# Weight differences and operand rounding moved within each half expert

### Which function is being tuned?

```python
def _moe_ref(x, w_gate, w1, w2):            # N=1536, D=512, E=8, F=1024
    P = balanced_softmax(x @ w_gate)
    out = np.zeros((N, D), dtype=np.float32)
    for e in range(E):
        h = np.maximum(x @ w1[e], 0.0)
        ye = h @ w2[e]
        out += P[:, e:e + 1] * ye
    return out
# _moe2_ref: the same with E=4 and given probabilities
...
x = attention(q, k, v)                       # 2 x 8 heads x 768 x 64
x = _moe_ref(x, **moe)
return _moe2_ref(x, **moe2)
```

### Which lines change?

VectorE no longer makes the four differences of the next half at the start of a half, ahead of its first addition. It makes them between its additions near the end of the side products. ScalarE no longer rounds the seven next operands in one block after its last relu, but four of them between the last three relus, and three behind.

```diff
-        def differences(dve, q):
-            dve.wait_ge(w1_in, 16 * (q + 1))
-            at_least(dve, ops_done, HALF_OPS * q)
-            dve.tensor_tensor(t1, b12, b11, ALU.subtract).then_inc(diff_done, 1)
-            dve.wait_ge(diff_done, 4 * q + 1)
-            dve.tensor_tensor(t3, b22, b12, ALU.subtract).then_inc(diff_done, 1)
-            dve.tensor_tensor(t2, b22, t1, ALU.subtract).then_inc(diff_done, 1)
-            dve.wait_ge(diff_done, 4 * q + 3)
-            dve.tensor_tensor(t4, b21, t2, ALU.subtract).then_inc(diff_done, 1)
+        def difference(dve, q, i):
+            if i == 0:
+                dve.wait_ge(w1_in, 16 * (q + 1))
+                at_least(dve, ops_done, HALF_OPS * q)
+                dve.tensor_tensor(t1, b12, b11, ALU.subtract).then_inc(diff_done, 1)
+            elif i == 1:
+                dve.wait_ge(diff_done, 4 * q + 1)
+                dve.tensor_tensor(t3, b22, b12, ALU.subtract).then_inc(diff_done, 1)
+            elif i == 2:
+                dve.wait_ge(diff_done, 4 * q + 2)
+                dve.tensor_tensor(t2, b22, t1, ALU.subtract).then_inc(diff_done, 1)
+            else:
+                dve.wait_ge(diff_done, 4 * q + 3)
+                dve.tensor_tensor(t4, b21, t2, ALU.subtract).then_inc(diff_done, 1)
...
                 keep_u4(act, q, 1)
+                more = not is_last_half(q)
+                if more:
+                    round_w1_op(act, q + 1, P1)
                 relu_c22(act, q, 1)
+                if more:
+                    round_w1_op(act, q + 1, P2)
                 relu_c12(act, q, 1)
+                if more:
+                    round_w1_op(act, q + 1, P6)
+                    round_w1_op(act, q + 1, P7)
                 relu_c21(act, q, 1)
-                if not is_last_half(q):
-                    for i in range(PRODUCTS):
+                if more:
+                    for i in (P5, P3, P4):
                         round_w1_op(act, q + 1, i)
...
         def pass_vector(dve, ph, p, begins=False, ends=False):
             for hf in range(2):
                 q = 2 * p + hf
-                if not is_last_half(q):
-                    differences(dve, q + 1)
+                more = not is_last_half(q)
                 add_c11(dve, q, 0)
...
                 rest_of_quarter(dve, q, 5, 0, 0, 1, c21)
+                if more:
+                    difference(dve, q + 1, 0)
+                    difference(dve, q + 1, 1)
                 add_c22(dve, q, 1)
+                if more:
+                    difference(dve, q + 1, 2)
                 rest_of_quarter(dve, q, 6, 1, 1, 1, c22)
                 rest_of_quarter(dve, q, 7, 1, 1, 0, chain_a[1])
+                if more:
+                    difference(dve, q + 1, 3)
                 add_c21(dve, q, 1)
```

More of the change, by code:

```diff
@@ L1676, in weights @@
                 dve.wait_ge(h_mm, H_TILES + EXTRA)
-                differences(dve, 0)
+                for i in range(4):
+                    difference(dve, 0, i)
             def sums_from(a, b):
```

### What does the profiler show before the change?

How to read it: one execution, slowest core, us unless ns; L and a number is a source line. 1 busy time by engine, 2 the same in 40 slices (tenths; PEclk the granted TensorE clock), 3 DMA queues, 4 the chain that set the end, 5 groups by cost and what they waited for, 6 DMA issues and landing times.

```text
span 1939.6 us, 24828 instructions
## 1 busy us (share of the span) xinstructions
PE 1708.2 (88%) x8423; PEld 1507.6 (78%) x8423; DVE 1019.0 (53%) x1708; ACT 677.9 (35%) x1371; POOL 706.1 (36%) x475
## 2 busy tenths in 40 slices
PE   7999978989988998899899889988988997899899
PEld 5877767878878887788787788877877886788788
DVE  7777375444444444764444444447554447444444
ACT  4555223233323323343333233233433323332332
POOL 3343023442433343343324333433433344334322
PEclk8999989999999999999899999999999998999999
DMA  6343011111121111111111121111112112111120
GB/s 180 109 130 104 35 45 44 62 47 65 43 65 65 43 65 47 63 44 66 44 65 43 65 65 43 65 51 58 44 66 66 43 65 76 65 45 58 51 65 33
DMA packets 70926, 121.13 MB, mean 62 GB/s; under 512 B 5824, under 2 KB 18112, under 8 KB 70848
## 3 DMA queue, kind: packets, MB, share of 16 engines
q1 hardware_dynamic: 69760, 118.02, 18.6%
q10 hardware_dynamic: 1088, 2.10, 0.4%
HBM read 116.96 MB, written 3.15 MB: 62 GB/s over the span
## 4 chain that ended last, share of the span: by engine, by line
issue 40%; PE 24%; POOL 21%; DVE 10%; DMA 3%; ACT 1%; POOLq 0%; ACTq 0%; SPq 0%; DVEq 0%
POOL w_ops L1283 14%; POOL w_lo L1302 7%; PE h_ps L901 3%; PE h_ps L902 3%; PE h_ps L903 3%; DMA stage<-moe_w 3%; PE y_ps L903 2%; PE y_ps L902 2%; PE y_ps L901 2%; DVE stage L1258 2%; PE x_ps L637 1%; PE pt_ps L620 1%; PE s_ps L606 1%; DVE acc L1611 1%; PE s_ps L303 1%
## 5 line engine op out<-in xcount | busy, mean ns | idle before, releaser
L1283 POOL TENSOR_TENSOR w_ops<-stage,w_ops 128x512 fp32r<-128x512 f32 x176 | 244.1, 1397 | 633.4 <-ACT w_ops L1278 633.4
L901 PE MATMUL y_ps<-w_hi,hh_hi 128*128 128x512 f32 x1056 | 413.3, 391 | 3.1 <-DVE acc L1611 3.0
L903 PE MATMUL y_ps<-w_hi,hh_lo 128*128 128x512 f32 x1056 | 413.6, 392 | 0.0
L902 PE MATMUL y_ps<-w_lo,hh_hi 128*128 128x512 f32 x1056 | 412.8, 391 | 0.0
L1302 POOL TENSOR_TENSOR w_lo<-stage,w_hi 128x1024 fp32r<-128x1024 f32 x88 | 221.6, 2519 | 457.0 <-ACT w_hi L1297 457.0
L901 PE MATMUL h_ps<-x_sums,w_ops 128*128 128x384 f32 x528 | 195.5, 370 | 201.4 <-ACT work L1509 184.6
L901 PEld LDWEIGHTS h_ps<-x_sums,w_ops 128*128 128x128 f32 x528 | 110.9, 210 | 217.7 <-ACT work L1509 136.9
L1590 DVE SCALAR_TENSOR_TENSOR hh_lo<-work,hh_hi 128x384 fp32r<-128x384 f32 x264 | 181.2, 686 | 131.0 <-ACT hh_hi L1532 96.8
L1611 DVE SCALAR_TENSOR_TENSOR acc<-y_ps,gate,acc 128x512 f32<-128x512 f32 x168 | 125.9, 749 | 204.7 <-PE y_ps L903 204.2
L901 PEld LDWEIGHTS y_ps<-w_hi,hh_hi 128*128 128x128 f32 x1056 | 198.3, 188 | 43.6 <-DVE acc L1611 6.1
L903 PEld LDWEIGHTS y_ps<-w_hi,hh_lo 128*128 128x128 f32 x1056 | 198.1, 188 | 42.0
(11 more groups left out here) (192 smaller groups left out, 3079.1 us busy)
## 6 DMA issues: line engine op xcount, KB each, us to landing
stage<-moe_w SPq DMA_DIRECT2D x88, 1024.0 KB, 5.0
v_sb<-v_windows SPq DMA_DIRECT2D x24, 256.0 KB, 3.2
k_raw<-k_twice SPq DMA_DIRECT2D x24, 256.0 KB, 2.9
k_sb<-k_windows SPq DMA_DIRECT2D x12, 256.0 KB, 2.8
q_raw<-q_twice SPq DMA_DIRECT2D x24, 128.0 KB, 3.1
result<-acc SPq DMA_DIRECT2D x12, 256.0 KB, 2.0
stage<-moe_w SPq DMA_DIRECT2D x4, 512.0 KB, 4.8
stage<-moe_w ACTq DMA_DIRECT2D x4, 512.0 KB, 4.4
```

The source lines that it names most:

```text
L901: pe.matmul(dst, w_hi, m_hi, start=first, stop=False, skip_group_check=adds_on)
L902: pe.matmul(dst, w_hi, m_lo, start=False, stop=False, skip_group_check=adds_on)
L903: return pe.matmul(dst, w_lo, m_hi, start=False, stop=last, skip_group_check=adds_on)
L1283: pool.tensor_tensor(w1_op(i, 1), RAW_OPS[i], w1_op(i, 0).bitcast(F32), ALU.subtract).then_inc(ops_done, 1)
```

### How long did it take before?

| | |
|---|---|
| time, median of 3 runs | 1940.21 us (1938.72 to 1942.7) |
| the profiled execution: time, span | 1941.36 us, 1939.6 us |
| TensorE matmul busy | 1708.2 us (88%) |
| VectorE busy | 1019.0 us (53%) |
| ScalarE busy | 677.9 us (35%) |
| GpSimd busy | 706.1 us (36%) |
| granted TensorE clock, mean | 0.949 of full speed |
| from one half expert to the next (L1575, at 1001.38 and 1039.04 us) | 37.66 us |

### Did it help?

Change in run time: -13.9%.

The changed kernel takes 1670.09 us (median of 4 runs, 1668.79 to 1670.33), against 1939.47 us for the kernel before (median of 4 runs on the same chip). The ratio is 0.8612, 95% interval 0.8592 to 0.8631: faster by 13.9%.

The account below looks back on a forecast made before the run. TensorE was taken to bound the kernel, pausing at each half expert's start. 1940 - 185 (pauses) - 73 (low clock) = 1682 us, plus about 13 us for remaining or new pauses: 1695 us, between 1668 and 1750 us.

Parts of the forecast that it names:

- That the pause hung on the first addition: Start of each half expert: with VectorE's first addition right behind product P2, ScalarE's copy is ready before P5 asks for it.
- The size of the pauses: TensorE's idle time ahead of P5's group that ends with ScalarE's late copy, 184.6 us over the program, should go.
- The low clock behind each pause: After each pause the granted clock is 0.58 for 4.10 us: 1.7 us a half, 73 us over 43 halves, should go.
- The 13 us added for pauses that stay or appear: About 13 us added for pauses staying at changes of phase, or appearing around relus and rests that GpSimd now disturbs.
- The second difference: On VectorE, averaging 2.32 us because GpSimd works beside it; near 0.7 us in the new place.
- ScalarE's roundings between the relus: Where the side products end, ScalarE has 7.6 us free for four roundings.
- The rival: Inserted differences and roundings delay the last additions and relus, 5 us a half plus low clock: about 1955 us; slower: 0.03.

### Why was the prediction right?

The forecast was 1695 us with a range of 1668 to 1750 us; measured are 1670.09 us, at the low end of it.

**The main cause.** In the kernel before, VectorE made four weight differences, with a wait for their load, ahead of the first addition of each half expert; ScalarE, working in order, sat in the relu of that addition, and its next copy came 4.3 us late on average (184.6 us in 43 waits) for TensorE's product P5. With the differences moved between later additions, and nothing of ScalarE's order changed, the kernel took 1678.74 us, 97% of the gain. With the change in full, and VectorE's first addition made late again by unused subtractions, it took 1943.29 us: 188.7 us of pauses in 43 waits, and nothing left of the gain.

**That the pause hung on the first addition.** Right. In the trace after, the copy is ready 0.2 us before P5 asks for it, and no such wait is left. That 0.2 us, 0.3 us in some halves, is also all the slack there is in 41 of the 44.

**The size of the pauses.** I took 185 us for them. TensorE's time without a matmul fell by 190.9 us, close enough: 3.8 us more fell at the changes of phase (waits of 16.8 us became 13.0 us), and 3.0 us of short waits for a weighed output nearly went.

**The low clock behind each pause.** Expected were 73 us; TensorE's busy time fell by 81.7 us. The trace before grants mostly 0.57 to 0.58 of the full clock (0.50 to 0.63 in all) for 4 us behind a pause of 3 us or more, a mean over the two levels (1.2 and 2.4 GHz), and in the half shown 1.00 for the rest; after the change the whole half has 1.00. The remainder of 8.7 us, 0.2 us a pause, fits the slower start of a group of matmuls behind a pause: the first two matmuls start 0.25 to 0.28 us apart instead of 0.17 us, and the last one before the pause, whose 0.33 us normally overlap with the next, counts in full. In a single half: 37.66 us became 31.02 us, 6.64 us less. The pause in it was 4.77 us long. The starts of the matmuls around it lay 5.11 us apart (1035.53 and 1040.64 us) where 0.17 us is normal, which makes 4.94 us, and the other 1.7 us are the clock with that slower start. The Trainium skill, in TensorE: Matmul & The Clock Gate, Part 1, says that the gate passes either all pulses or half of them, and that activity releases the throttle. The trace agrees: matmuls of 384 columns start 0.17 us apart at the full clock and 0.32 us apart just behind a pause.

**The 13 us added for pauses that stay or appear.** This is the step that failed, though only in size. No new pause appeared. And the pauses that stay, at the changes of phase (16.8 us before, 13.0 us after), are not among the 43 waits that make the 185 us; they were never taken off the time, so nothing had to be added for them. 1940 - 185 - 73 = 1682 us was already too high by 12 us, since both terms were somewhat small (by 5.9 and 8.7 us in the profiled executions), and the addition made it 25 us. That the time still fell into the range owes to the width of the range below the forecast, 27 us. The rests of VectorE that now share their time with GpSimd did become longer (686 to 1061 ns on average, 264 of them, 99 us in all), but none of them ended a wait of TensorE.

**The second difference.** I put its 2.3 us down to GpSimd beside it and expected 0.7 us in the new place. Shown: 0.69 us in all 44 cases after. The cause was tested too. With only the first addition moved ahead of the differences, two of the four took some 2.8 us each beside GpSimd, TensorE paused 2.4 us in nearly each half before P4, and the kernel took 1806.48 us; with GpSimd's work at that place cut to 8 of 512 columns, all four took 0.7 us, and it took 1679.79 us. The Trainium skill, in SBUF — State Buffer, section Who interferes with whom, says that a VectorE instruction with two inputs in SBUF contends with a GpSimd instruction that reads SBUF, and one with at most one such input, outside the two-port modes, does not. The traces agree: the differences (two inputs in SBUF) take 0.69 us alone and some 2.8 us beside a rest of the second weights, while an addition that reads one input from PSUM keeps its 0.56 us in the midst of a rest of GpSimd, here in the kernel after:

```profile
1044.08 0.56 DVE L1597 TENSOR_TENSOR work<-x_ps,work 128x384 f32<-128x384 f32 x1
```

```profile
1043.49 1.74 POOL L1287 TENSOR_TENSOR w_ops<-diff_sb,w_ops 128x512 fp32r<-128x512 f32 x1
```

The same holds for all 130 instructions of 384 columns with one input in PSUM that ran beside GpSimd for over 0.3 us there: 0.54 to 0.56 us.

**ScalarE's roundings between the relus.** The prediction gave them no price. They are worth 8.65 us beside VectorE's part, most of it at the changes of phase, where GpSimd is done earlier and two of VectorE's sums for the next phase take 0.96 instead of 1.94 us. They also cost something: the last of the four differences takes 1.31 us beside GpSimd in 43 of 44 cases, where it takes 0.68 us with VectorE's part alone; no wait of TensorE comes of it. Alone they bring 89 us (1850.49 us), because the next load is then issued 5 us earlier in the half and the differences begin without waiting for it (57.8 us in 38 waits before, 1.9 us in one then).

**The rival** was that the inserted work holds back the last additions and relus, by 5 us a half with the low clock behind it, for about 1955 us; by its own terms it is (5 + 1.7) x 43 = 288 us on 1682 us, 1970 us. It did not happen: VectorE was busy for 7.86 us of the 9.00 us in which it was inserted, and TensorE for all of them.

### What carries over to other kernels?

Where engines work their lists in order, work for the next stage belongs where its engine has slack and the next consumer is far, not at the head of a stage, where the first link of a chain of three engines waits behind it. Put it also where GpSimd is idle, if both read SBUF: the same four instructions took 7.0 us right behind the first addition, and 3.4 us in the kernel after, from some 9 us later on. And count a pause of TensorE by more than its length; here 4.8 us idle cost 6.6 us.

### What did the runs show of the hardware that was not expected?

A pause does not always cost the clock. Of the 36 pauses of 2.9 to 3.0 us from 420 us on in the kernel with ScalarE's part alone, 13 were followed by 4 us at the full granted clock and 23 by 4 us at 0.50 to 0.70. Two of them, as stretches of 4 us from the end of the pause, with the clock in the third column from the right:

```profile
1028.50:1032.50 4.00, 4.00 (x15) 4.00 (x16) 0.72 (x2) 1.56 (x3) 2.37 (x1) 0.60 0.00 0
1064.19:1068.19 4.00, 4.00 (x23) 4.00 (x24) 1.32 (x4) 2.80 (x5) 2.40 (x1) 1.00 0.00 0
```

In the first, 15 matmuls run in 4 us, in the second 23. Of 36 pauses of 2.4 to 2.5 us in the kernel with only the first addition moved, 32 kept the full clock. In the kernel before, none of the 35 pauses of 4.3 us and more from 420 us on did. So the price of a pause rose with its length in a step. From one half to the next are 31.02 us without a pause. With one of 2.4 us and the clock kept it was 34.02 us, a price of 3.0 us. With one of 3.0 us it was 34.31 us where the clock was kept and 35.69 us where it fell, 3.3 or 4.7 us. With one of 4.8 us it was 37.66 us, 6.6 us. What decides in a single case whether the clock falls, these runs do not show.

GpSimd and VectorE stretch one another by about a whole instruction. A difference takes 0.69 us alone and up to 2.9 us beside a rest of GpSimd that itself takes 2.4 to 2.7 us; beside the shorter rests of the first weights, 1.6 to 1.8 us long there, it takes 1.31 us. In between lies little: of the 176 differences in the kernel with only the first addition moved, 90 took 0.7 us, 85 took 2.6 to 2.9 us and one 2.0 us. GpSimd's own rests of the first weights rose from 1397 to 1502 ns on average when VectorE's rests fell beside them.
